# No state update in the last attention chunk, and VectorE forming part of the weight remainders of the first expert

## The edit

Three things are changed. In the last chunk the step B4 (two matmuls per group of four heads and the two additions to the state) is left out, and the counts of its semaphores follow. The first half of the first expert's weights is split differently: ScalarE's pieces 0 to 2 stay in the dense layer's last block (slices 6, 7, 8) and VectorE instead of GpSimd forms their remainders there; ScalarE's pieces 3 to 5 move to the third slice of the dense layer's tail, and GpSimd forms their remainders once the last x_lo is written. For the second half, VectorE instead of GpSimd forms all six remainders, each at the start of the block after the one in which ScalarE copies it.

```diff
--- before.py
+++ after.py
@@ -167,8 +167,20 @@
         def f_count(c, w, bank, kind, g):
             return nth(c, w, len(F_USES[bank % 2]), F_USES[bank % 2].index((kind, g // 2)))
 
+        def last_chunk(c):
+            return isinstance(c, int) and c == C - 1
+
+        def b_uses_before(c, w, bank):
+
+            uses = B_USES[bank % 2]
+            if last_chunk(c):
+                kept = [u for u in uses if u[0] != "B4"]
+                return c * (W * len(uses)) + w * len(kept), kept
+            return c * (W * len(uses)) + (w * len(uses)), uses
+
         def b_count(c, w, bank, kind, g):
-            return nth(c, w, len(B_USES[bank % 2]), B_USES[bank % 2].index((kind, g // 2)))
+            earlier, uses = b_uses_before(c, w, bank)
+            return earlier + (uses.index((kind, g // 2)) + 1)
 
         def on_vector(step, g):
 
@@ -449,7 +461,7 @@
                     dve.wait_ge(B_filled[even], b_count(c, w, even, "B3", g))
                     y = Y[g // 2][:, 4 * (g % 2):4 * (g % 2) + 4, :]
                     nc.vector.tensor_tensor(y, y, cols4(O_bank[even]), ALU.add).then_inc(B_drained[even], 1)
-                if name == "B4":
+                if name == "B4" and not last_chunk(c):
 
                     dve.wait_ge(B_filled[odd], b_count(c, w, odd, "B4", g))
                     for b in range(2):
@@ -552,7 +564,7 @@
                     if not (isinstance(c, int) and c == C - 1 and w == W - 1):
                         pe.wait_ge(F_drained[i], f_count(*after(c, w), i, "F2", 2 + g))
                     if not (isinstance(c, int) and c == 0 and w == 0):
-                        pe.wait_ge(B_drained[i], nth(c, w, len(B_USES[i % 2]), -1))
+                        pe.wait_ge(B_drained[i], b_uses_before(c, w, i)[0])
 
                 if name == "B1":
 
@@ -591,7 +603,7 @@
 
                     for gg in (2 * g, 2 * g + 1):
                         pe.wait_ge(B_drained[2 * (gg % 2)], b_count(c, w, 2 * (gg % 2), "B3", gg))
-                    pe.wait_ge(B_drained[2 * g + 1], b_count(c, w, 2 * g + 1, "B4", 2 + g))
+                    pe.wait_ge(B_drained[2 * g + 1], b_count(c, w, 2 * g + 1, "B2" if last_chunk(c) else "B4", 2 + g))
                     y = Y[g][:].rearrange("p h d -> p (h d)")
                     for m in range(MC):
                         last = nc.tensor.transpose(O_bank[2 * g + 1][:, m * P:(m + 1) * P], y[:, m * P:(m + 1) * P], ident)
@@ -719,8 +731,8 @@
                 nc.scalar.activation(rec[i][:], rec[i][:], ACT.Exp, scale=-1.0).then_inc(rec_ready, 1)
             if isinstance(tb, int) and tb == 0 and AHEAD + f < len(pieces):
                 split(AHEAD + f)
-            if isinstance(tb, int) and tb == NB - 1:
-                extra(f)
+            if isinstance(tb, int) and tb >= NB - 1:
+                extra((tb - NB + 1) * FC + f)
             if f == LAG - 1 and past(tb, f, LAG)[0]:
 
                 for m in range(MC):
@@ -840,8 +852,8 @@
     PIECES = NB
     PW = 2 * GW // PIECES
     SH = 1
-    FIRST = (6, 7, 8, 10, 11, 12)
     DF = F1 // P
+    FIRST = {6: [0], 7: [1], 8: [2], DF + 2: [3, 4, 5]}
     assert FC == TC == 4 and NB % RB == 0 and DF >= 16
 
     with ExitStack() as ctx:
@@ -1005,9 +1017,8 @@
                                         ALU.subtract).then_inc(wlo_ready, 1)
 
             dense.pool(pool)
-            for i in range(PIECES):
-                if i % (PIECES // 2) == 0:
-                    pool.wait_ge(*dense.w2_read(DF // 2 if i else DF // 4))
+            pool.wait_ge(*dense.x_split(NB - 1))
+            for i in range(PIECES // 2, PIECES):
                 split(0, 0, i)
 
             def step(e, g, tb):
@@ -1019,7 +1030,7 @@
                         if 1 <= slot - 2 <= ROUNDS:
                             pool.wait_ge(csum_ready, slot - 2)
                             nc.gpsimd.partition_all_reduce(col[:, 1, :], col[:, 0, :], P, RADD).then_inc(call_ready, 1)
-                if not last_group(e, g):
+                if not last_group(e, g) and not (first(e) and g == 0):
                     split(e + g, 1 - g, tb)
 
             run(step)
@@ -1039,8 +1050,8 @@
                 if f == 0:
                     act.wait_ge(gate_loaded, 16)
                     nc.scalar.copy(gate[:, :, 0, :], gate_in[:].rearrange("p (m e) -> p m e", m=MC)).then_inc(ghi_ready, 1)
-                if f in FIRST:
-                    split(0, 0, FIRST.index(f))
+                for i in FIRST.get(f, []):
+                    split(0, 0, i)
 
             dense.act(act, prepare)
 
@@ -1067,11 +1078,21 @@
 
         @block.vector
         def _(dve):
+            def split(g, i):
+
+                dve.wait_ge(whi_ready, g * PIECES + i + 1)
+                cols = slice(i * PW, (i + 1) * PW)
+                nc.vector.tensor_tensor(w[g][1][:, cols], stage[:, cols], w[g][0][:, cols].bitcast(F32),
+                                        ALU.subtract).then_inc(wlo_ready, 1)
+
             def prepare(f):
                 if f == 1:
                     dve.wait_ge(ghi_ready, 1)
                     nc.vector.tensor_tensor(gate[:, :, 1, :], gate_in[:].rearrange("p (m e) -> p m e", m=MC),
                                             gate[:, :, 0, :].bitcast(F32), ALU.subtract).then_inc(glo_ready, 1)
+                for i in FIRST.get(f, []):
+                    if i < PIECES // 2:
+                        split(0, i)
 
             dense.dve(dve, prepare)
             for tb in range(NB):
@@ -1159,6 +1180,10 @@
 
             def step(e, g, tb):
                 n = steps_before(e, g, tb)
+                if first(e) and g == 0 and tb > 0:
+                    split(1, tb - 1)
+                if first(e) and g == 1 and tb == 0:
+                    split(1, PIECES - 1)
                 for j in range(FC):
                     dve.wait_ge(hi_ready, n * FC + j + 1)
                     nc.vector.scalar_tensor_tensor(out=r[1][:, j, :], in0=h_bank[j][:], scalar=0.0,
```

## The program it belongs to

```python
def _attn_ref(q, k, v, beta):                     # B, H, S, D = 4, 8, 768, 48
    k_n = k / (np.linalg.norm(k, axis=-1, keepdims=True) + 1e-06)
    state = zeros((B, H, D, D))
    for t in range(S):
        y[:, :, t] = einsum('bhd,bhde->bhe', q[:, :, t], state)
        v_old = einsum('bhde,bhd->bhe', state, kt)
        state = state + bt * einsum('bhd,bhe->bhde', kt, vt - v_old)
    return y                                      # the last state is not returned

def _moe_ref(x, w_in, w_out):                     # dense: 3072 tokens, 384 -> 2048 -> 384
    h = x @ w_in
    return (h * tanh(softplus(h))) @ w_out

def _moe2_ref(x, w_gate, w1, w2):                 # 8 experts, each 384 -> 1024 -> 384
    P = exp(x @ w_gate - max)
    for _ in range(8):
        P /= P.sum(1) + 1e-09; P /= P.sum(0) + 1e-09; P *= N / E
    for e in range(E):
        out += P[:, e:e + 1] * (np.maximum(x @ w1[e], 0.0) @ w2[e])
```

## Where the time went without the edit

| | |
|---|---|
| median of 3 runs | 2526.39 us (2525.36 to 2532.54) |
| time of the profiled execution | 2523.98 us |
| its span | 2522.2 us |
| TensorE matmul busy | 2454.2 us, 97% |
| TensorE weight load busy | 2068.8 us, 82% |
| VectorE busy | 1294.9 us, 51% |
| ScalarE busy | 874.8 us, 35% |
| GpSimd busy | 430.3 us, 17% |
| mean granted TensorE clock | 0.973 |
| attention, from the span's start to about | 525 us |
| dense layer, first matmul to last x_lo, about | 531 to 938 us |
| experts, to the end, from about | 939.5 us |

### Profiler output for the unedited kernel

How to read it: one execution, slowest core, us unless ns; L and a number is a source line. 1 busy time by engine, 2 the same in 40 slices (tenths; PEclk the granted TensorE clock), 3 DMA queues, 4 the chain that set the end, 5 groups by cost and what they waited for, 6 DMA issues and landing times.

```text
span 2522.2 us, 38123 instructions
## 1 busy us (share of the span) xinstructions
PE 2454.2 (97%) x15288; PEld 2068.8 (82%) x15288; DVE 1294.9 (51%) x2423; ACT 874.8 (35%) x1900; POOL 430.3 (17%) x350
## 2 busy tenths in 40 slices
PE   6999899989999999899999999999999999999999
PEld 5889888878888878788888888888888888888887
DVE  5766557668777774533333333333333333333344
ACT  5867567846666651111111111111111111111111
POOL 7665556400000010100000000000000000000000
PEclk8988789989999999999999999999999999999999
DMA  1110010021000001101101101011011011011013
GB/s 61 44 44 23 23 44 23 17 71 31 0 0 0 13 16 30 41 12 47 42 13 46 42 13 42 13 46 42 9 51 42 9 46 42 14 46 42 17 26 71
DMA packets 59020, 79.11 MB, mean 31 GB/s; under 512 B 37600, under 2 KB 38368, under 8 KB 56928
## 3 DMA queue, kind: packets, MB, share of 16 engines
q1 hardware_dynamic: 54400, 63.33, 8.2%
q10 hardware_dynamic: 4464, 13.50, 1.6%
HBM read 71.81 MB, written 5.01 MB: 30 GB/s over the span
## 4 chain that ended last, share of the span: by engine, by line
PE 74%; DVE 3%; issue 2%; ACT 0%; DMA 0%; POOL 0%; DVEq 0%; ACTq 0%; POOLq 0%
PE ex_h L52 37%; PE ex_y L52 37%; DVE de_hg L770 1%; DVE de_en L757 0%; DVE de_g_lo L750 0%; ACT de_g_hi L703 0%; DVE de_en L755 0%; DMA de_stage<-w_in 0%; DVE de_w_lo L739 0%; POOL ex_w_lo L1004 0%; DVE x_lo L779 0%; DVE ex_term L1120 0%; DVE ex_row L1084 0%; DVE ex_acc L1134 0%; POOL ex_col L1021 0%
## 5 line engine op out<-in xcount | busy, mean ns | idle before, releaser
L1164 DVE SCALAR_TENSOR_TENSOR ex_r_lo<-ex_h,ex_r_hi 128x512 fp32r<-128x512 f32 x384 | 264.6, 689 | 930.9 <-ACT ex_r_hi L1054 930.9
L1054 ACT ACTIVATE ex_r_hi<-ex_h 128x512 fp32r<-128x512 f32 x384 | 230.0, 599 | 1294.2 <-PE ex_h L52 1294.2
L52 PE MATMUL ex_y<-ex_r_hi,ex_w_hi 128*128 128x512 f32 x1152 | 449.0, 390 | 6.7 <-POOL ex_w_lo L1004 6.7
L52 PE MATMUL ex_y<-ex_r_hi,ex_w_lo 128*128 128x512 f32 x1152 | 448.8, 390 | 0.0
L52 PE MATMUL ex_y<-ex_r_lo,ex_w_hi 128*128 128x512 f32 x1152 | 448.8, 390 | 0.0
L52 PE MATMUL ex_h<-x_hi,ex_w_hi 128*128 128x512 f32 x1152 | 448.4, 389 | 0.0
L52 PE MATMUL ex_h<-x_lo,ex_w_hi 128*128 128x512 f32 x1152 | 448.4, 389 | 0.0
L52 PE MATMUL ex_h<-x_hi,ex_w_lo 128*128 128x512 f32 x1152 | 448.3, 389 | 0.0
L1004 POOL TENSOR_TENSOR ex_w_lo<-ex_stage,ex_w_hi 128x512 fp32r<-128x512 f32 x96 | 123.9, 1290 | 1680.7 <-ACT ex_w_hi L1036 1645.2
L52 PEld LDWEIGHTS ex_y<-ex_r_hi,ex_w_hi 128*128 128x128 f32 x1152 | 216.6, 188 | 52.1 <-POOL ex_w_lo L1004 7.1
L52 PEld LDWEIGHTS ex_h<-x_hi,ex_w_hi 128*128 128x128 f32 x1152 | 216.5, 188 | 45.2 <-issue 0.2
(11 more groups left out here) (134 smaller groups left out, 3347.6 us busy)
## 6 DMA issues: line engine op xcount, KB each, us to landing
ex_stage<-w_exp SPq DMA_DIRECT2D x15, 1536.0 KB, 6.4
ex_pb<-p_rows SPq DMA_DIRECT2D x90, 256.0 KB, 3.4
at_qT<-q_t ACTq DMA_DIRECT2D x10, 512.0 KB, 4.2
at_v_in<-v ACTq DMA_DIRECT2D x11, 384.0 KB, 3.2
at_k_in<-k ACTq DMA_DIRECT2D x10, 384.0 KB, 4.7
out<-ex_stage SPq DMA_DIRECT2D x60, 64.0 KB, 1.9
de_stage<-w_in SPq DMA_DIRECT2D x8, 384.0 KB, 3.3
de_stage<-w_out SPq DMA_DIRECT2D x8, 384.0 KB, 3.2
```

Of the source, the lines that this page charges most:

```text
L52: return nc.tensor.matmul(out, lhsT, rhs, start=start, stop=stop)
L1054: nc.scalar.activation(r[0][:, j, :], h_bank[j][:], ACT.Relu).then_inc(hi_ready, 1)
L1164: nc.vector.scalar_tensor_tensor(out=r[1][:, j, :], in0=h_bank[j][:], scalar=0.0, in1=r[0][:, j, :].bitcast(F32), op0=ALU.max, op1=ALU.sub ...
```

## Forecast, written ahead of the run

TensorE was taken to bound nearly all of the kernel. The terms 9.0 + 3.5 + 1.3 = 13.8 us off 2526.4 gave 2512.6 us, with a range of 2509.0 to 2518.5 us.

## Timing with the edit

Faster: a run takes 0.74% less time than it did.

| | before | after |
|---|---|---|
| median of 4 runs | 2525.88 us (2524.46 to 2532.54) | 2508.47 us (2506.63 to 2510.29) |
| ratio | 1 | 0.9926, 95% interval 0.9911 to 0.9941 |
| time and span of the profiled execution | 2523.98, 2522.2 us | 2509.04, 2507.3 us |
| TensorE matmul busy | 2454.2 us | 2446.4 us |
| GpSimd busy | 430.3 us | 419.4 us |

The kernel is faster by 17.4 us in medians; by the interval 15 to 22 us. The two profiled executions differ by 14.9 us in span. The forecast was a gain of 13.8 us, that is 2512.6 us, with 2509.0 as the low end of the range, so the measured time lies just under it.

What follows compares the result with a forecast made beforehand.

Steps and rivals of the forecast that it cites:

- The main cause, the second half's weights: First expert: VectorE takes the six pieces, so TensorE's 6.7 us wait and 2.3 us of slow clock both go, 9.0 us.
- the 2.3 us of the clock: First expert, behind the 6.68 us wait: clock granted at 0.50 costs some 2.3 us more until it is back.
- The step that failed: Dense layer: what is added stays hidden, as VectorE waits for ScalarE's rounding where the split fits; no saving named.
- VectorE's average of 202 busy in 260 us: Dense layer: VectorE's busy time, given as the ground that the added splits stay hidden.
- The late pieces of the first half: GpSimd's three pieces start when x_lo is done (935.99 + 2.05), need 3 x 1.29 us, and are wanted at 945.68.
- The dropped state updates: Last chunk of attention: update running alone at the end, about 3.5 us; the other, among the merge steps, counted 1.3.

## Review

### Why the forecast fell short

The change gained 17.4 us in medians where 13.8 us were forecast (2508.47 us, with a range that began at 2509.0). The direction and the main cause were right: the six remainder pieces of the second half's weights had kept TensorE waiting. One term of the sum was missing, 2.9 us in the dense layer, and the term for the state updates was too small by the medians.

**The main cause, the second half's weights: forecast 9.0 us, measured 9.4 us in the pair of traces.** TensorE had waited 6.7 us for GpSimd's sixth remainder piece and then ran at 1.2 GHz (granted clock 0.50 from 1050 to 1055 us). With these six pieces on VectorE and nothing else changed, the experts' part of the trace shrank from 1582.7 to 1573.3 us, the same as in the changed kernel, and the kernel took 2517.39 us against 2525.32. The forecast that the wait and the slow clock behind it both go held; for the 2.3 us of the clock this pair of traces gives 2.7, and the five kernels with the wait 2.2 to 3.0. Over all traces in which GpSimd kept these pieces the part took 1581.1 to 1582.7 us, so the gain is 7.8 to 9.4 us. It is the largest part of the whole: 9.4 of 14.9 us in the traces, 7.9 of 17.4 us in medians.

**The step that failed: that the pieces moved inside the dense layer's last block add and remove nothing.** The forecast held that the added pieces stay hidden and named no saving there. It argued from VectorE's average of 202 busy in 260 us, taken over blocks in which GpSimd did nothing, and put the price of GpSimd's work in the last block at nothing without asking for it. It had one: each of its six subtractions there began just ahead of a VectorE multiply with two SBUF inputs and stretched it from 0.68 to about 1.67 us. VectorE's cycle became 4.91 us where TensorE's is 4.08, and from the fourth piece on TensorE waited, 2.9 us in all (dense layer 408.1 to 405.2 us). Moving only these six pieces to VectorE, at the same slices and with ScalarE's copies in place, removed the same 2.9 us from the trace; this is the mechanism shown. That kernel's time, 2521.91 us against 2525.32 with an interval from 5 us faster to 1.3 us slower, agrees but would not have shown it alone. Giving three of the pieces back to GpSimd in the changed kernel stretched three multiplies again and cost nothing (dense layer 404.7 us, kernel 2508.65 us): three delays of 1 us fit into VectorE's lead over TensorE, six did not. With 2.9 us added the forecast sum would have been 16.7 us, that is 2509.7 us from the 2526.39 us used then, inside the range.

**The late pieces of the first half: hidden, as forecast.** GpSimd's three, started at 932.6 us behind the last x_lo, ended at 936.4 us, and TensorE had no wait for them.

**The dropped state updates: forecast 3.5 and 1.3 us, measured 4.6 and 1.5 us in medians when dropped one at a time, 6.7 us together** (interval 5.6 to 11.9). The order was right, but the 4.8 us of both lie below the interval for both: this term was too small, by 1.9 us in medians. At the end of attention the work removed was 3.6 us on TensorE, from the start of the left-out matmuls to that of the transposes; it did not run alone, as the forecast had it, since VectorE's additions to the state, 0.52 us for each pair, ran beside it and went too. From the start of the last wave's matmuls that form U to the first dense matmul the traces with the last wave's update in place took 22.7 (before), 22.3, 23.4 and 21.5 us, those without it 18.7 (changed kernel), 18.6, 18.2 and 15.8 us. In the last of these the clock fell later, and the 32 matmuls of U for the outputs took 4.14 us instead of the 6.22 to 6.83 us of all other traces. So this stretch gains about 4 us; from one pair of single traces to another it is between 2.8 and 7.6, as the place of the clock's fall moves.

**What stays open.** In the changed kernel's trace the start-up of attention ran against the gain: TensorE's first matmuls on the inverses (at_ident_h by at_Z) started at 23.2 us instead of 20.4, since matmuls at full clock are first seen at 22.0 us instead of 15.3, and the first product of the last wave's state came at 503.1 us instead of 501.7. In all five kernels with an update left out those first matmuls started at 21.7 to 23.5 us and that product at 502.4 to 504.6; in the three with both in place it was 20.2 to 20.4 and 501.0 to 501.7 us. So the traces part by kernel, but they part within the first 25 us, more than 400 us before the first instruction that was left out, so the missing work itself cannot be the reason. What is, is open, with one trace of each kernel. The kernel without the first wave's update alone had a further fall of the clock, to 0.50 from 500 to 505 us, and its first dense matmul came at 534.2 us, later than in the kernel before; whether the edit or chance brought it is open too, so its 1.5 us rest on medians alone, which do not tell it from none. Nor is it settled why the unprofiled medians gain more from attention (6.7 us) than the profiled pair (2.6 us): that the updates' medians one by one add up to 6.1 us speaks for scatter of the single traces, but doesn't prove it.

### What to carry to other kernels

Before moving work off an engine, look at what its neighbours do while it works: when an instruction's duration has two values in one group (0.68 and 1.67 us here), look for a partner that blocks it. An engine that is only 17% busy can be the one that costs. Judge slack from the very block in which the work lies and not from the blocks before it, and compare the cycle of the helper engines (3.92 us) with that of the limiting one (4.08 us): here 0.16 us per slice was all that could pay a delay back. A wait of the limiting engine is worth more than itself when its clock falls with it: in this pair of traces 9.4 us for a wait of 6.7.

### What the runs showed of the hardware that was not expected

- GpSimd's subtraction of 1.29 us, reading SBUF, held up a VectorE multiply with two SBUF inputs that started 0.1 to 0.5 us behind it, until it was done (892.12 us, then 0.56 us more). This happened in all 33 meetings in the dense layer's last block, over the six kernels that have them: 1.39 to 1.75 us for the multiply instead of 0.68, and 1.28 to 1.30 us for GpSimd.
- A turn of GpSimd between a partition all-reduce and a subtraction costs "issue" time, in which it waits for nothing that the trace shows: 6.7 to 7.6 us before a subtraction and 5.7 to 6.2 us before a reduce, over the five kernels that alternate. Eight reduces with nothing between them show none of it. In the Trainium skill, "GPSIMD Engine Reference", section "2.1 Instruction dispatch", the first call to a freshly loaded kernel is said to pay a load of about 6 us that no instruction shows; the rows show idle time of about that size, and no run here shows what is loaded.
- TensorE's clock fell to half within attention's last steps, in the kernel before while the matmul record showed it busy 5.00 of 5.00 us. By an estimate this was at about 513 us in the kernel before and at 517 to 518 us in the one without the last wave's update (worked out from the granted clock's mean of 0.79 from 510 to 515 us and of 0.75 from 515 to 520 us), behind a run of 128x48 and 128x96 matmuls; the same 32 matmuls took between 4.14 and 6.83 us by where it fell.
